# Opening of an attention and MLP kernel: q and k of the first half sequence transposed by blocks of 96 tokens, pooled outputs added last

**Profile.** One profiled execution on the slowest core, in us unless ns is written; L12 is line 12 of the kernel. 1 busy time (PEld: TensorE's weight loads), 2 busy tenths in 40 slices (PEclk: granted clock), 3 DMA queues, 4 the chain that ended last, 5 costly groups with the idle time before them and its releaser, 6 DMA issues.

```text
span 795.8 us, 14067 instructions
## 1 busy us (share of the span) xinstructions
PE 770.9 (97%) x5553; PEld 742.5 (93%) x5553; DVE 551.6 (69%) x705; ACT 355.5 (45%) x963; POOL 278.5 (35%) x248
## 2 busy tenths in 40 slices
PE   8999999999999999899999999999999999999995
PEld 7899899999989999889999999999999999899994
DVE  5677878899948999867977057656676564844561
ACT  4777675363665363654363567542124110511112
POOL 6666722447822558435444322445000000000000
PEclk9999999999999999999999999999999999999999
DMA  8991420040510140510100223240022001210002
GB/s 176 269 279 53 98 61 1 16 99 1 130 30 1 46 100 1 130 31 1 45 13 19 80 74 90 81 135 1 2 80 80 1 1 26 82 52 2 1 1 79
DMA packets 53137, 49.07 MB, mean 62 GB/s; under 512 B 23784, under 2 KB 45064, under 8 KB 52304
## 3 DMA queue, kind: packets, MB, share of 16 engines
q1 hardware_dynamic: 50500, 47.45, 22.0%
q10 hardware_dynamic: 2572, 0.73, 0.4%
HBM read 36.81 MB, written 10.32 MB: 59 GB/s over the span
## 4 chain that ended last, share of the span: by engine, by line
PE 74%; DVE 15%; DMA 3%; ACT 3%; SPq 2%; issue 1%; ACTq 0%; DVEq 0%
PE PS L780 22%; PE PS L782 22%; PE PS L781 22%; DVE qk L1601 3%; SPq L629 2%; DVE sc L1548 2%; DVE tmp L1589 2%; DVE tmp L1539 2%; PE PS L822 1%; PE PS L1027 1%; DMA out<-late 1%; PE PS L805 1%; DMA qk<-q 1%; DVE prs L1624 1%; DMA WOr<-k 1%
## 5 line engine op out<-in xcount | busy, mean ns | idle before, releaser
L2184 POOL TENSOR_TENSOR G<-g,G 128x288 fp32r<-128x288 f32 x128 | 148.9, 1164 | 216.9 <-ACT G L1285 216.6
L780 PE MATMUL PS<-G,WO 128*128 128x288 f32 x512 | 155.8, 304 | 1.8 <-DVE WO L1684 1.2
L781 PE MATMUL PS<-G,WO 128*128 128x288 f32 x512 | 151.7, 296 | 0.0
L782 PE MATMUL PS<-G,WO 128*128 128x288 f32 x512 | 151.4, 296 | 0.0
L780 PE MATMUL PS<-XS,WI 128*128 128x288 f32 x480 | 145.0, 302 | 0.0
L781 PE MATMUL PS<-XS,WI 128*128 128x288 f32 x480 | 141.4, 295 | 0.0
L782 PE MATMUL PS<-XS,WI 128*128 128x288 f32 x480 | 141.3, 294 | 0.0
L1280 ACT ACTIVATE PS<-PS 128x288 f32<-128x288 f32 x128 | 50.9, 397 | 133.1 <-PE PS L782 120.4
L780 PEld LDWEIGHTS PS<-G,WO 128*128 128x128 f32 x512 | 96.6, 189 | 4.8 <-issue 3.3
L781 PEld LDWEIGHTS PS<-G,WO 128*128 128x128 f32 x512 | 97.4, 190 | 0.0
L782 PEld LDWEIGHTS PS<-G,WO 128*128 128x128 f32 x512 | 97.1, 190 | 0.0
(11 more groups left out here) (238 smaller groups left out, 1579.9 us busy)
## 6 DMA issues: line engine op xcount, KB each, us to landing
x_scratch<-x2s SPq DMA_DIRECT2D x8, 576.0 KB, 4.1
late<-x_scratch SPq DMA_DIRECT2D x12, 384.0 KB, 3.8
out<-late SPq DMA_DIRECT2D x15, 256.0 KB
qk<-q SPq DMA_DIRECT2D x6, 576.0 KB, 5.0
qk<-k SPq DMA_DIRECT2D x3, 1152.0 KB, 7.7
vb<-v SPq DMA_DIRECT2D x3, 1152.0 KB, 8.0
WOr<-moe_w_out SPq DMA_DIRECT2D x6, 512.0 KB, 7.5
WIr<-moe_w SPq DMA_DIRECT2D x19, 128.0 KB, 2.3
```

The source lines that it names most:

```text
L780: mm(dst, wt(HI), xt_(HI), start=first, stop=False, skip_group_check=onto)
L781: mm(dst, wt(HI), xt_(LO), start=False, stop=False, skip_group_check=onto)
L782: return mm(dst, wt(LO), xt_(HI), start=False, stop=last, skip_group_check=onto)
L2184: Q.tensor_tensor(G[:, s % NGR, LO], g32[:, s % 2], G[:, s % NGR, HI].bitcast(f32), ALU.subtract).then_inc(g_ready, 1)
```

**Starting point.**

| what | value |
| --- | --- |
| time, median of 3 runs | 798.53 us (797.08 to 798.86) |
| the profiled execution, its own time | 797.49 us |
| its span in the trace | 795.8 us |
| TensorE (PE) busy | 770.9 us, 97% of the span |
| VectorE (DVE) / ScalarE (ACT) / GpSimd (POOL) busy | 551.6 / 355.5 / 278.5 us |
| chain that ended last, by engine | PE 74%, DVE 15%, DMA 3%, ACT 3% |

**Reference program.**

```
# q, k, v: (4 batches, 8 heads, 576 tokens, 64), float32
def _attn_ref(q, k, v):
    factor = 4; Sd = S // factor; scale = 1 / sqrt(D)
    q_d, k_d, v_d = (x.reshape(B, H, Sd, factor, D).mean(axis=3) for x in (q, k, v))
    out_up = np.repeat(sm_attn(q_d, k_d, v_d), factor, axis=2)      # pooled attention, 144 x 144 per head
    mask = np.abs(pos[:, None] - pos[None, :]) < factor             # band: 3 tokens to either side
    scores = np.where(mask, scale * q @ k^T, -1e9)
    out_local = softmax(scores) @ v
    return out_up + out_local

x = attention output as (2304 tokens, 512)
x = relu(x @ w_in) ** 2 @ w_out                                     # 512 -> 2048 -> 512
h = maximum(x @ w1, x @ w2, x @ w3) floored at 0                    # 512 -> 768
out = h @ w_out2                                                    # 768 -> 512
```

**Patch.** q and k of the first half are now loaded in three pieces each, whole blocks of 96 query rows and of 96 to 100 key rows (one token to a partition, all 8 heads), four pieces on SyncE's queue and two on ScalarE's; the small extra load of the 4 keys behind the half is gone. Each piece is turned for all four head pairs together into one bank and copied by one instruction, so that block 0 is scored before blocks 1 and 2 are turned. The mask's matmuls are a task of their own, placed ahead of the feature transposes that follow. Block outputs 0 and 1 now come before the pooled outputs, and the pooled outputs are added after block 2 by 4 matmuls of 288 columns (before: 8 matmuls of 96 or 192 columns, in two places). The filler transposes go from 68 to 40, and the orders on ScalarE and VectorE follow; both halves of block 1's turned probabilities move from ScalarE to VectorE.

```diff
-    ROWS3 = HT // TRI
+    K_BLOCKS = [(0, QR + POOL), (QR + POOL, 2 * QR + POOL), (2 * QR + POOL, HT + POOL)]
...
-    opening = [(kind, c) for c in range(KC) for kind in ("qT", "kT")] + [("kE",)]
-    opening += pair("S", 0) + [("kP",)] + pair("S", 1) + pair("ps", 0) + pair("ps", 1) + pair("S", 2) + pair("P", 0)
-    opening += pair("pt", 0) + pair("pt", 1) + [("po", 0), ("po", 1)] + pair("P", 1) + [("block", 0), ("add", 0, 1), ("add", 1, 1)]
-    opening += [("block", 1)] + pair("P", 2) + [("add", 2, 2), ("add", 3, 2), ("block", 2)]
-    BANK_OF = {("kE",): 4, ("kP",): 5, ("po", 0): 2, ("po", 1): 3}
+    opening = [("qT", 0), ("kT", 0), ("mask", 0)] + pair("S", 0) + [("qT", 1), ("kT", 1), ("mask", 1), ("qT", 2), ("kT", 2)]
+    opening += pair("S", 1) + [("mask", 2), ("kP",)] + pair("S", 2) + pair("ps", 0) + pair("ps", 1) + pair("P", 0)
+    opening += pair("pt", 0) + pair("pt", 1) + pair("P", 1) + [("block", 0), ("block", 1), ("po", 0), ("po", 1)]
+    opening += pair("P", 2) + [("block", 2)] + [("add", c) for c in range(KC)]
+    BANK_OF = {("kP",): 5, ("po", 0): 2, ("po", 1): 3}
...
-    for c, bk in enumerate((4, 6, 0, 2)):
-        BANK_OF.update({("qT", c): bk, ("kT", c): bk + 1, ("first", c): 4 + c})
+    for t, bk in enumerate((2, 4, 2)):
+        BANK_OF.update({("qT", t): bk, ("kT", t): bk + 1})
     for c in range(KC):
-        BANK_OF.update({("qF", c): c % 2, ("kF", c): c % 2})
+        BANK_OF.update({("qF", c): c % 2, ("kF", c): c % 2, ("first", c): 4 + c})
...
-    IDLE = {("qT", 0): 20, ("qT", 2): 6, ("kT", 2): 6, ("S", 0, 0): 6, ("S", 2, 0): 3, ("P", 0, 0): 7, ("pt", 0, 0): 3,
-            ("pt", 1, 0): 3, ("po", 0): 12, ("P", 1, 0): 2}
+    IDLE = {("qT", 0): 14, ("qT", 2): 3, ("kP",): 6, ("P", 0, 0): 3, ("pt", 1, 0): 4, ("P", 1, 0): 4, ("po", 0): 6}
...
-        def first_tokens(x, n):
-            return x[0][KC * n:KC * (n + 1), :HT, :].rearrange("h (p t) d -> t p h d", t=TRI)
+        def first_rows(w, t):
+            return ((QR * t, QR * (t + 1)) if w == 0 else K_BLOCKS[t])
+
+        def load_first(e, w, t):
+            lo, hi = first_rows(w, t)
+            e.dma_start(first_half(w)[:hi - lo, t], (q, k)[w][0][:, lo:hi, :].rearrange("h p d -> p h d")).then_inc(first_loaded[w][t], 16)
...
-            for n in range(2):
-                for t in range(TRI):
-                    sp.dma_start(first_half(0)[:, t, KC * n:KC * (n + 1)], first_tokens(q, n)[t]).then_inc(first_loaded[0][n], 16)
+            for t in range(TRI):
+                load_first(sp, 0, t)
+            load_first(sp, 1, TRI - 1)
...
-            def features(which, c):
-                task = (("qT", "kT")[which], c)
+            def features(which, t):
+                task = (("qT", "kT")[which], t)
                 ps = bank(task)
-                pe.wait_ge(first_loaded[which][c // 2], 16 * TRI)
-                for t in range(TRI):
-                    last = nc.tensor.transpose(ps[:, ROWS3 * t:ROWS3 * (t + 1)], two_heads(first_half(which), c, t), ident[:ROWS3, :ROWS3])
+                pe.wait_ge(first_loaded[which][t], 16)
+                lo, hi = first_rows(which, t)
+                for c in range(KC):
+                    last = nc.tensor.transpose(ps[:, (hi - lo) * c:(hi - lo) * (c + 1)], two_heads(first_half(which)[:hi - lo], c, t),
+                                               ident[:hi - lo, :hi - lo])
                 full(last, task)
-
-            def features_behind():
-                ps = bank(("kE",))
-                pe.wait_ge(behind_loaded, 16)
-                for c in range(KC):
-                    last = nc.tensor.transpose(ps[:, POOL * c:POOL * (c + 1)], view(behind[:, 2 * c:2 * c + 2], "p h d -> p (h d)"),
-                                               ident[:POOL, :POOL])
-                full(last, ("kE",))
...
-            def block_scores(i):
+            def block_masks(i):
                 ps = [bank(task) for task in pair("S", i)]
-                half, at = i // BL, QR * (i % BL)
+                half = i // BL
                 if i == 0:
                     pe.wait_ge(unseen_copied, 2)
                 elif i == BL:
...
                 for e in range(2):
                     mm(view(ps[e][:QR, :KC * KR], "p (c k) -> p c k", c=KC), ones_r,
                        mask_r[:, which].unsqueeze(1).broadcast_to([QR, KC, KR]), start=True, stop=False)
-                if i % BL == 0:
+
+            def block_scores(i):
+                ps = [PS[:, ATT[bank_of(0, task)]] for task in pair("S", i)]
+                half, at = i // BL, QR * (i % BL)
+                if half == 0:
+                    read(pe, 0, ("qT", i))
+                    read(pe, 0, ("kT", i))
+                elif i == BL:
                     for c in range(KC):
-                        for kind in (("qT", "kT"), ("qF", "kF"))[half]:
+                        for kind in ("qF", "kF"):
                             read(pe, 0, (kind, c))
-                    if half:
-                        pe.wait_ge(k_edges_made, 2)
-                    else:
-                        read(pe, 0, ("kE",))
+                    pe.wait_ge(k_edges_made, 2)
                 for c in range(KC):
                     last = [mm(ps[e][:QR, KR * c:KR * (c + 1)], all_qT[half][64 * e:64 * e + 64, c, at:at + QR],
...
-                                  start=i == 0, stop=i == BL - 1)
-                    if i == BL - 1:
-                        full(last, FIRSTS[c])
+                                  start=i == 0, stop=False)
                 if i < BL - 1:
                     last.then_inc(outputs_made, 1)
 
-            def add_pooled(c, blocks):
+            def add_pooled(c):
                 if c == 0:
                     pe.wait_ge(od_first_made, 1)
                     pe.wait_ge(spread_made, 3)
-
-                for tokens in (slice(0, QR * blocks), slice(QR * blocks, HT)):
-                    mm(PS[:, ATT[bank_of(0, ("first", c))], tokens], od_first[:, P * c:P * (c + 1)], spread[:, tokens], start=False, stop=False)
+                full(mm(PS[:, ATT[bank_of(0, FIRSTS[c])], :HT], od_first[:, P * c:P * (c + 1)], spread, start=False, stop=True), FIRSTS[c])
...
-            act.dma_start(behind, k[0][:, HT:HT + POOL, :].rearrange("h t d -> t h d")).then_inc(behind_loaded, 16)
-            for n in range(2):
-                for t in range(TRI):
-                    act.dma_start(first_half(1)[:, t, KC * n:KC * (n + 1)], first_tokens(k, n)[t]).then_inc(first_loaded[1][n], 16)
+            for t in range(TRI - 1):
+                load_first(act, 1, t)
             act.wait_ge(ident_made, 1)
...
             copy_unseen(0)
-            for c in range(KC):
-                q_features("qT", c)
+            q_first_features(0)
+            q_first_features(1)
+            for e in range(2):
+                block_exps(0, e)
+            q_first_features(2)
+            block_exps(1, 0)
             scale_sums(0)
-            for i in range(2):
-                for e in range(2):
-                    block_exps(i, e)
+            block_exps(1, 1)
             for a in range(2):
                 for e in range(2):
                     pooled_exps(a, e)
...
                     pooled_turned(a, e)
             for e in range(2):
                 block_exps(2, e)
-            for e in range(2):
-                block_turned(1, e)
...
-                k_features("kT", c)
-            k_features_behind()
+            k_first_features(0)
+            block_lows(0)
+            k_first_features(1)
+            k_first_features(2)
+            block_lows(1)
             sum_q(0)
-            block_lows(0)
             pooled_k_features()
-            block_lows(1)
-            pooled_lows(0)
             block_normed(0)
-            pooled_lows(1)
-            block_lows(2)
+            for a in range(2):
+                pooled_lows(a)
             for e in range(2):
                 block_turned(0, e)
             block_normed(1)
+            block_lows(2)
+            for e in range(2):
+                block_turned(1, e)
+            block_normed(2)
             pooled_normed()
-            block_normed(2)
             block_turned(2, 1)
```

More of the change, by code:

```diff
@@ L146, in attention_and_two_mlps @@
             put(place, 0, b, X[t:t + 1])
-    SEQ = [(0, t) for t in opening if t[0] not in ("block", "add")] + [(0, t) for t in FIRSTS]
+    SEQ = [(0, t) for t in opening if t[0] not in ("mask", "block", "add")] + [(0, t) for t in FIRSTS]
     SEQ += [bt for key in sorted(PLAN) for bt in PLAN[key]]
@@ L309, in first_half @@
         def first_half(w):
-            return tokens[:ROWS3, w, FIRST_TOKENS[w]:FIRST_TOKENS[w] + TRI * DM].rearrange("p (t h d) -> p t h d", t=TRI, h=NH)
+            return tokens[:, w, FIRST_TOKENS[w]:FIRST_TOKENS[w] + TRI * DM].rearrange("p (t h d) -> p t h d", t=TRI, h=NH)
         def second_half(w):
             return tokens[:UNITS, w, SECOND_TOKENS[w]:SECOND_TOKENS[w] + POOL * DM].rearrange("p (t h d) -> p t h d", t=POOL, h=NH)
```

(37 more changed lines are left out.)

**Forecast.** TensorE was taken as almost always busy from the first MLP matmul, so the hand-over at 32.94 us counted. It would come at 26.3 + 1.8 + 0.9 + 2.0 = 31.0; 798.5 - 1.9 gives 796.6 us, range 795.0 to 798.8.

**Effect.** Change in run time: +1.3%.

| | before | after |
| --- | --- | --- |
| time, median of 4 runs each | 798.35 us (797.08 to 798.86) | 810.40 us (801.87 to 811.12) |
| ratio, 95% interval | | 1.013 (1.0072 to 1.0189) |
| the profiled execution, its own time | 797.49 us | 810.0 us |
| its span | 795.8 us | 808.3 us |
| mean granted clock of TensorE | 0.996 | 0.981 |

The kernel became slower. Three of the four runs lie at 810 to 811 us with a granted clock of 0.981, one at 801.87 us with 0.992.

What follows compares the result with a forecast made beforehand.

Steps and rivals of the forecast that it cites:

- The sum: Opening up to the hand-over: 26.3 + 1.8 + 0.9 + 2.0 = 31.0 us, a gain of 1.9 us.
- the other way out: Opening: 40 instead of 68 fillers lower TensorE's rate, VectorE's crowded order delays; hand-over 2 us later, 800.5 us; slower 0.11.
- From the first MLP matmul on, what counts is when the opening hands over.: First MLP onward: TensorE almost always busy, order unchanged, so the hand-over, 32.94 us before, sets the time.
- The front gain: Start of the opening: whole blocks loaded first let block 0 be scored 4 to 5 us earlier than 11.97 us.
- The bytes up to pooled v are the same, GpSimd finishes its sums at 23.99.: Opening, loads and GpSimd: same bytes up to pooled v, so its sums still finish only at 23.99 us.
- The pooled outputs start right behind: Opening, TensorE: pooled outputs start right behind GpSimd's sums, at 24.06 us, no earlier than before, and end at 26.32.
- work taken off the tail: Between pooled outputs and hand-over: 6.62 us before; block 1's probabilities and block outputs 0 and 1 no longer follow.
- The tail of 4.7 us behind the pooled outputs: Pooled outputs' end to hand-over: normalising and turning probabilities 1.8 us, block 2's output 0.9, pooled additions 2.0.
- A rival delay: Opening, VectorE: block 1's added copies delay block 2's normalised probabilities; part of the 800.5 us case, slower 0.11.

**Why the prediction was wrong.**

The prediction was 796.6 us, within 795.0 to 798.8, and the kernel took 810.4 us. Main cause: TensorE's clock. In the profiled execution it fell to its lower level twice in and behind the opening, for some 20 us in all, and the opening also started at the lower rate. With nothing changed but more filler transposes, 90 in place of 40 and put where TensorE was empty, the granted clock stayed at 1.00 there and the kernel took 800.0 us (1.0026 of the kernel before, in place of 1.013). That is about 10 of the 12 us by the medians, 8 by the ratios, which also count the one run at 801.87 us. The other 2 us are the order of the work.

So two steps failed. The sum had no term for the clock, which stood only as the other way out at 2 us, and it cost 8 to 10 us. And the pooled outputs were to start right behind pooled v, at 24.06 us, and started at 32.22.

- **"From the first MLP matmul on, what counts is when the opening hands over."** Held for the order, not for the clock. The hand-over went from 32.94 to 41.78 us, 8.8 us, and the MLP's first matmuls too ran at the lower level until about 46.5 us, so that its first result was read 10.6 us later (120.39 against 109.78 us). Of the 12.5 us more of span the last 1.9 appear later, outside the opening: between 330 and 350 us the clock was low for 6.8 us (before: 3.4 us). Why that differs between the two executions was not tested.
- **The front gain.** Block 0 was to be scored 4 to 5 us earlier. It was at 8.13 us, 3.8 earlier, just short of that, and at 6.94 to 7.82 us, 4.2 to 5.0 earlier, when 20 fillers in place of 14 had raised the rate before the first data came. Right but for the clock.
- **"The bytes up to pooled v are the same, GpSimd finishes its sums at 23.99."** Missed by 2.4 us: 26.40 us in the changed kernel, and 24.35 to 24.88, 0.4 to 0.9 late, with the clock held. GpSimd sums k before v and waits for the whole of k; with blocks in the order 0, 1, 2 and the scores of block 0 between them, the last of k is copied later, and GpSimd starts at 14.13 us (11.62 to 12.50 with the clock held) in place of 11.12. In the changed kernel it then works without a pause, so the late k does delay v. With the clock held it still waited for the load of v in two of three profiled executions, 0.7 and 0.9 us (before: 1.2), and there the late k costs nothing; in those its sums of v also took longer than before (8.5 and 8.7 us against 8.3), and why is not known.
- **"The pooled outputs start right behind" was the other step that failed.** They started 8.2 us later, at 32.22 us, of which 2.4 us are the late pooled v, and with the clock held still at 28.65 us, when pooled v had been ready for 3.8 us. The change had put block outputs 0 and 1 ahead of them in TensorE's order. Block outputs are summed in four banks, two of which hold block 2's scores until ScalarE has taken their exponentials, and VectorE's minima for these had moved from 20.92 to 24.04 us. The prediction credited the block outputs' new place as work taken off the tail and did not ask what they wait for. Two edits show it, each with the clock held: with the pooled outputs ahead of the block outputs and the fillers moved along, the hand-over was 33.36 us in place of 35.38 and the time 1.0007 of before in place of 1.0026; with only the minima put back to their old place, 33.55 us and 1.0007 (0.55 us of that earlier hand-over comes from loads that were in sooner in that execution), with an interval up to 1.0026. A first try with the pooled outputs ahead, but with 16 fillers left where they had nothing to fill, took 799.8 us, no clear gain: these fillers cost 1.9 us at the higher level, 3.35 in the execution traced.
- **The tail of 4.7 us behind the pooled outputs.** With the clock held it was 4.5 us (30.89 to 35.38), of which 1.8 us up to block 2's output, 0.8 for that output and 1.8 for the pooled additions up to the hand-over, against 1.8, 0.9 and 2.0 taken. Right. At the lower level it was 6.9 us (34.87 to 41.78), additions 4.2.
- **The clock as the other way out.** Fillers going from 68 to 40 were named as the strongest way to a slower kernel, with 800.5 us, and slower got 0.11. The direction was right and the lower rate came, but 2 us was priced for what cost 8 to 10. Fewer fillers as such cost 2 to 3 us in the median: in the old order the table of 40 gave 801.5 us, with a start at the lower rate and no fall in the profiled opening. They do not leave the old order safe either, as one of those 10 executions took 811.8 us at a mean granted clock of 0.978. The old table of 68 in the new order still gave 806.2 us, with the clock at 0.50 from 26 to 29 and from 36 to 42 us. Whether it is the number of fillers that holds the clock in the new order, or their places in its waits, the runs do not separate. What was seen ahead of the falls: TensorE was busy for 1.56 of the 3 us from 19 to 22 us in the changed kernel, just ahead of its first fall, and for 2.1 of the 6 us from 20 to 26 us in the new order with the old table. A rival delay was named on VectorE, through block 2's normalised probabilities; what came late there were block 2's minima, by 3.1 us.

The Trainium skill, "TensorE: Matmul & The Clock Gate", Part 1, says that the throttled clock is the default and that activity lifts it, with two levels only. The traces agree: at the start, 14 fillers of 128 columns took 3.25 us, 232 ns each, and 6 of them in the fast part of the opening 0.82 us, 137 ns each; and both falls came behind or within waits of TensorE: the first, at about 23 us, after a stretch of 1.56 us busy in the 3 us from 19 to 22, the second, at about 36.5 us, in a wait of 1.2 us. The Trainium skill, same page, section "HAM oscillation — how this bites in real kernels", tells of a wait that lets the clock fall and makes the work behind it start slow. Here the work behind each fall ran at 1.2 GHz for about 10 us, and the run whose gaps were filled had neither fall. Why the clock fell in some executions of one kernel and not in others stays open.

Even with the clock held and the pooled outputs first the new opening gains nothing: 33.36 us against 32.94. Pooled v was ready 0.8 us later there (24.76 against 23.99 us), and both block outputs, 1.54 us, stand behind the pooled outputs again. Early minima and the pooled outputs first were not tried together.

**What to carry to other kernels.**

Before an order of work is called shorter, ask of each task that moves ahead what it waits for, its output banks too, and what stands behind it in the same queue: a task that is put in front of a ready one delays it by its own wait. Filler work belongs in the gaps and not at fixed tasks; when the order changes, the gaps have to be looked for anew, both those of the start and each wait in the middle, and a filler whose gap has gone costs its full time. When runs of one kernel lie 1% apart, compare their mean granted clocks first, and compare the same instruction's duration in two places before trusting the clock column near the start of a trace.

**What the runs showed of the hardware.**

- The two slow stretches of the changed kernel lasted about 10 us each, and TensorE was busy for almost all of the second (10.29 of 11 us from 36 to 47): there the clock did not come back as soon as work did. The stretch behind a single wait of 1.2 us was several times as long as the wait. In other runs slow stretches were shorter, 3 us (26 to 29 us with the old table of 68) and 7 us (25 to 32 us with the pooled outputs first and 90 fillers).
- The granted-clock column reads 1.00 at the start of the traces while durations are those of the lower level: 1.71 against 0.96 us for the same 16 matmuls, up to 12 us in the changed kernel and to about 16 us in the old order with 40 fillers.
- The kernel before is not safe from falls of the clock either: of 46 runs made beside the experiments, two took 805.2 and 805.1 us with a mean granted clock of 0.984, the others 796.5 to 800.6 us. With 40 fillers in its order, one of 10 took 811.8 us (0.978), while the changed kernel with 40 took 801.87 us (0.992) once in four.
